# Finer waits for the first Fourier product, and another order of the normalisations

## The diff under test

In four places the order of the work or of the waits is another; no operation is added or left out.

- `dft1`, its first unit (`n` = 0): TensorE waits for each of the three folds ahead of the matmuls that use it, and for the edge row ahead of the last matmul, and no longer for all of them ahead of the first.
- `j` = 2 of `ch` 1 and 2: ScalarE and VectorE read the bank of that first unit (`side_hi`, `side_lo` of unit 0) earlier in their orders, and TensorE does down unit 5 ahead of product S1 and not behind it.
- `j` = 5 of `ch` 1 and 2, on VectorE: the second hidden sum and the normalisation 1 come ahead of the low parts of the next pair's first up-weights; the third hidden sum and the normalisation 2 come behind the low parts of the hidden layer; the next pair's corner low part (`up_corner_lo`) comes behind side unit 3.
- pair `j` = 5 of `ch` 1: TensorE does down unit 11 ahead of side unit 5.

```diff
--- before.py
+++ after.py
@@ -638,13 +638,13 @@
                     fold_hi(ch - 1, 2)
                 if p >= 2:
                     down_hi(p - 1, 1)
+                if fourier and j == 2:
+                    side_hi(ch, j, 0)
                 snapshot(p, 1)
                 act.wait_ge(x_ready, 3 * p + 1)
                 if p:
                     act.wait_ge(down_done, 12 * (p - 1) + 3)
                 relu_hi(h0h[:, first], snap[:, 0, :])
-                if fourier and j == 2:
-                    side_hi(ch, j, 0)
                 up_first_hi(p + 1)
                 if ch == 0 and 1 <= j <= 4:
                     n = j - 1
@@ -1011,12 +1011,15 @@
                     ln_stats(ch - 1, 0)
                 if fourier and j == 5:
                     ln_stats(ch - 1, 2)
+                if fourier and j == 2:
+                    side_lo(ch, j, 0)
                 hidden_lo(p, 1, h0l[:, first], snap[:, 0, :], h0h[:, first])
                 if fourier and j == 1:
                     hidden_sum(p, 2, 2, 5)
                     fold_odd(ch - 1, 1)
-                if fourier and j == 2:
-                    side_lo(ch, j, 0)
+                if fourier and j == 5:
+                    hidden_sum(p, 2, 2, 5)
+                    ln_norm(ch - 1, 1)
                 up_first_lo(p + 1)
                 if ch == 0 and 1 <= j <= 4:
                     n = j - 1
@@ -1025,27 +1028,28 @@
                 if not (fourier and j in (2, 3)):
                     side_lo(ch, j, 0)
                 side_lo(ch, j, 1)
-                if not (fourier and j == 1):
+                if not (fourier and j in (1, 5)):
                     hidden_sum(p, 2, 2, 5)
                 if fourier and j == 4:
                     ln_norm(ch - 1, 0)
-                if fourier and j == 5:
-                    ln_norm(ch - 1, 1)
                 if p == 0:
                     token_out(1, 4)
                     token_out(1, 5)
                 if fourier and j == 1:
                     fold_lo(ch - 1, 0)
-                if fourier and j == 5:
-                    ln_norm(ch - 1, 2)
                 hidden_lo(p, 2, h1l[:, p % 2, second], snap[:, 2, :], h1h[:, p % 2, second])
                 if ch and j == 0:
                     add_out(ch - 1, 0)
                 hidden_lo(p, 3, h1l[:, p % 2, first], bank[6][:, 0:HALF], h1h[:, p % 2, first])
-                up_corner_lo(p + 1)
+                if fourier and j == 5:
+                    hidden_sum(p, 3, 1, 7)
+                    ln_norm(ch - 1, 2)
+                else:
+                    up_corner_lo(p + 1)
                 if fourier and j == 1:
                     row_sum(ch - 1)
-                hidden_sum(p, 3, 1, 7)
+                if not (fourier and j == 5):
+                    hidden_sum(p, 3, 1, 7)
                 side_lo(ch, j, 2)
                 blocks = EMPTY != SIDE[ch].get(j, EMPTY) and SIDE[ch][j][3][0] == "b2"
                 if not blocks and not (fourier and j == 1):
@@ -1250,10 +1256,7 @@
             def dft1(b, n, o):
 
                 if n == 0:
-                    pe.wait_ge(el_ready, NA * (b + 1))
-                    pe.wait_ge(rl_ready, b + 1)
                     pe.wait_ge(cl_ready, 4)
-                    pe.wait_ge(zero_ready, b + 1)
                 if n in (2, 3):
                     cols = slice(HALF + (n - 2) * L, HALF + (n - 1) * L)
                     for a in range(NA):
@@ -1269,9 +1272,13 @@
                 else:
                     cols = slice(n * L, (n + 1) * L)
                     for a in range(NA):
+                        if n == 0:
+                            pe.wait_ge(el_ready, NA * b + a + 1)
                         mm3(o[:, 0:NK1], eh[b][:, a, cols], el[b][:, a, cols], c1h[:, a, 0:NK1], c1l[:, a, 0:NK1],
                             a == 0, False)
-
+                    if n == 0:
+                        pe.wait_ge(zero_ready, b + 1)
+                        pe.wait_ge(rl_ready, b + 1)
                     last = mm(o[:, 0:NK1], rhl[b][:, cols], e1r[:, 0:NK1], start=False, stop=True)
                 last.then_inc(t1_done, 1)
 
@@ -1437,6 +1444,9 @@
                     pe.wait_ge(sum_lo, 2)
                 product(p, S3, T3, bank[6], False)
                 pe.wait_ge(x_ready, 3 * p + 1)
+                behind = ch in (1, 2) and j == 2
+                if behind:
+                    down(p - 1, 5)
                 units = SIDE[ch].get(j, EMPTY)
                 for i in (1, 0):
                     if units[i]:
@@ -1446,7 +1456,8 @@
                 elif j == 0:
                     pe.wait_ge(sum_lo, 2 * event(ch, NA))
                 product(p, S1, T1, bank[7], True)
-                down(p - 1, 5)
+                if not behind:
+                    down(p - 1, 5)
                 down(p - 1, 6)
                 pe.wait_ge(snap_ready, 3 * p + 3)
                 pe.wait_ge(clo_ready, p + 1)
@@ -1464,8 +1475,12 @@
                 down(p - 1, 9)
                 side(p, 4)
                 down(p - 1, 10)
-                side(p, 5)
-                down(p - 1, 11)
+                if ch == 1 and j == 5:
+                    down(p - 1, 11)
+                    side(p, 5)
+                else:
+                    side(p, 5)
+                    down(p - 1, 11)
             for n in range(12):
                 down(NP - 1, n)
 
```

## The program it belongs to

```python
def _attn_ref(q, k, v, lam):
...
        intra = np.einsum('bhic,bhjc->bhij', qb, kb) * Dmask[None]
        intra = np.einsum('bhij,bhjd->bhid', intra, vb)
        inter = np.einsum('bhid,bhde->bhie', qb * lam_pow[None], kv_state)
        out[:, :, sl] = intra + inter
...
def _moe_ref(x, w_tok1, w_tok2, w_ch1, w_ch2):
    xt = x.transpose(0, 2, 1)
    h = np.maximum(xt @ w_tok1, 0.0) @ w_tok2
    u = x + h.transpose(0, 2, 1)
    h2 = np.maximum(u @ w_ch1, 0.0) @ w_ch2
    return (u + h2).astype(np.float32)
...
def _moe2_ref(x, w_ch1, w_ch2):
    X = np.fft.fft(x, axis=1)
    X = np.fft.fft(X, axis=2)
    mixed = np.real(X).astype(np.float32)
    u = x + mixed
    mu = np.mean(u, axis=-1, keepdims=True)
    var = np.mean((u - mu) ** 2, axis=-1, keepdims=True)
    un = (u - mu) / np.sqrt(var + 1e-06)
    ch = np.maximum(un @ w_ch1, 0.0) @ w_ch2
    return (u + ch).astype(np.float32)
...
    return _moe2_ref(x=_moe_ref(x=x, **moe_kwargs), **moe2_kwargs)
```

## Baseline

| | |
|---|---|
| median of 3 runs | 580.08 us (579.68 to 580.78) |
| the profiled execution | 580.83 us, its span 579.0 us |
| PE busy | 565.3 us (98%) |
| PE weight load busy | 501.1 us (87%) |
| DVE busy | 359.7 us (62%) |
| ACT busy | 253.2 us (44%) |
| POOL busy | 244.6 us (42%) |
| granted TensorE clock | 9 or more tenths of full speed in all 40 slices |
| chain that ended last | PE 77%, DVE 16%, issue 3%, ACT 2%, DMA 1% |

### Profiler output for the unedited kernel

One profiled execution on the slowest core, in us unless ns is written; L12 is line 12 of the kernel. 1 busy time (PEld: TensorE's weight loads), 2 busy tenths in 40 slices (PEclk: granted clock), 3 DMA queues, 4 the chain that ended last, 5 costly groups with the idle time before them and its releaser, 6 DMA issues.

```text
span 579.0 us, 9534 instructions
## 1 busy us (share of the span) xinstructions
PE 565.3 (98%) x3602; PEld 501.1 (87%) x3602; DVE 359.7 (62%) x634; ACT 253.2 (44%) x510; POOL 244.6 (42%) x241
## 2 busy tenths in 40 slices
PE   7999999999999999999989999999999999999997
PEld 6889887989898987899869978998888988989996
DVE  5676868676643895376969953769754643443333
ACT  2565434655544453334454533344453344344330
POOL 3342236366634453304767533047654333333311
PEclk9999999999999999999999999999999999999999
DMA  8980211422322120211112202111212122221142
GB/s 306 378 309 3 72 37 42 141 66 72 92 74 72 56 73 19 73 55 55 37 56 72 74 19 73 56 54 37 74 54 91 55 74 72 74 64 50 52 145 110
DMA packets 24157, 49.11 MB, mean 85 GB/s; under 512 B 2472, under 2 KB 3632, under 8 KB 24112
## 3 DMA queue, kind: packets, MB, share of 16 engines
q1 hardware_dynamic: 23520, 46.70, 23.8%
q0 software_dynamic: 448, 1.71, 1.0%
q10 hardware_dynamic: 144, 0.10, 0.1%
HBM read 45.35 MB, written 3.15 MB: 84 GB/s over the span
## 4 chain that ended last, share of the span: by engine, by line
PE 77%; DVE 16%; issue 3%; ACT 2%; DMA 1%; SPq 0%; DVEq 0%; ACTq 0%
PE banks L1095 12%; PE banks L1094 12%; PE banks L1093 12%; PE banks L1358 10%; PE banks L1360 9%; PE banks L1361 9%; DVE al L705 3%; PE banks L1172 2%; PE banks L1118 2%; PE banks L1181 2%; DVE u L875 2%; PE banks L1154 2%; DVE snap L992 1%; DVE h0l L778 1%; PE banks L1197 1%
## 5 line engine op out<-in xcount | busy, mean ns | idle before, releaser
L338 POOL TENSOR_TENSOR w2l<-raw,w2h 128x512 fp32r<-128x512 f32 x56 | 75.6, 1350 | 160.6 <-ACT w2h L453 160.6
L1358 PE MATMUL banks<-th,al 128*128 128x384 f32 x392 | 132.5, 338 | 1.2 <-DVE snap L992 0.4
L1360 PE MATMUL banks<-tl,ah 128*128 128x384 f32 x392 | 132.2, 337 | 0.0
L1361 PE MATMUL banks<-th,ah 128*128 128x384 f32 x392 | 132.0, 337 | 0.0
L453 ACT ACTIVATE snap<-banks 128x384 f32<-128x384 f32 x84 | 41.2, 491 | 137.0 <-PE banks L1361 129.8
L705 DVE TENSOR_TENSOR al<-raw,ah 128x512 fp32r<-128x512 f32 (+1 forms) x112 | 89.6, 820 | 5.0 <-ACT ah L453 3.9
L992 DVE TENSOR_TENSOR snap<-banks,snap 128x384 f32<-128x384 f32 x84 | 46.4, 552 | 65.9 <-PE banks L1361 65.5
L1358 PEld LDWEIGHTS banks<-th,al 128*128 128x128 f32 x392 | 73.6, 188 | 11.2 <-issue 3.1
L1360 PEld LDWEIGHTS banks<-tl,ah 128*128 128x128 f32 x392 | 73.5, 188 | 5.9
L1361 PEld LDWEIGHTS banks<-th,ah 128*128 128x128 f32 x392 | 73.6, 188 | 0.0
L338 POOL TENSOR_TENSOR raw<-raw 128x256 f32<-128x256 f32 x84 | 69.9, 848 | 2.2
(11 more groups left out here) (172 smaller groups left out, 890.6 us busy)
## 6 DMA issues: line engine op xcount, KB each, us to landing
raw<-w1b_dram SPq DMA_DIRECT2D x16, 512.0 KB, 3.2
raw<-w2b_dram SPq DMA_DIRECT2D x32, 256.0 KB, 3.0
raw<-w1a_dram SPq DMA_DIRECT2D x12, 512.0 KB, 3.2
raw<-w2a_dram SPq DMA_DIRECT2D x24, 256.0 KB, 3.2
kTs<-kT_dram SPq DMA_DIRECT2D x8, 384.0 KB, 6.0
qTs<-qT_dram SPq DMA_DIRECT2D x8, 384.0 KB, 7.0
kns<-kn_dram SPq DMA_DIRECT2D x8, 384.0 KB, 7.5
vns<-vn_dram SPq DMA_DIRECT2D x8, 384.0 KB, 5.4
```

Of the source, the lines that this page charges most:

```text
L338: return nc.gpsimd.tensor_tensor(o, i0, i1, ALU.subtract)
L1358: mm(o[:, 0:HALF], al[:, a, cols], th[b][:, t, k, :], start=start and k == 0, stop=False, skip_group_check=True)
L1360: mm(o[:, 0:HALF], ah[:, a, cols], tl[b][:, t, k, :], start=False, stop=False, skip_group_check=True)
L1361: last = mm(o[:, 0:HALF], ah[:, a, cols], th[b][:, t, k, :], start=False, stop=(k == 1), skip_group_check=True)
```

## Measured

Change in run time: -0.86%.

| | before | after |
|---|---|---|
| median | 580.36 us (579.68 to 580.78, 4 runs) | 575.34 us (575.03 to 576.64, 4 runs) |
| span of the profiled execution | 579.0 us | 573.3 us |

The ratio is 0.9914, with a 95% interval of 0.9901 to 0.9928: faster by 5.0 us. A second measurement of the same change, in another session, gave 575.20 us beside 581.0 us, ratio 0.99 (0.9884 to 0.9917).

A forecast was written before the change was run, and what follows sets the result against it. TensorE was taken to bound the kernel, busy for 565.3 of 579.0 us. Gains of 1.7 + 0.6 + 0.3 + 1.7 + 0.4 = 4.7 us, less 0.2 us, gave a forecast of 575.6 us, range 574.6 to 577.8 us.

The forecast's parts named there:

- only idle time of TensorE counts and that no work is saved: Whole kernel: TensorE busy 565.3 of 579.0 us, so only its vanishing idle time counts; no operation is added or removed.
- The wait of 1.7 us in front of the first Fourier product goes in full: First Fourier unit, both batches: matmuls of the first two folds take 1.13 us, longer than the 0.85 us wait; 1.7 us go.
- The 0.6 us before the second Fourier product and the 0.3 us before product S1 go: Second Fourier unit: earlier reading of the first's result saves 0.6 us; down unit 5 ahead of S1 covers 0.3 us.
- The normalising pairs give 1.7 + 0.4 us: Both normalising pairs: h1l ends about 1 us sooner, saving 1.7 us before the first transpose, 0.4 us at a hidden-sum product.
- The 0.7 us before the last transposes give nothing: First normalising pair: 0.7 us counted as nothing, since ScalarE and VectorE, leading to the next MLP's first products, would be waited for.
- A slower kernel through side unit 5 and the delayed corner part, 581.4 us: Bank 7 freed later, next MLP's first products wait: 2 us more at each of three places; slower by over 0.2%: 0.03.
- The 0.2 us taken off for waits that come up behind: Deduction of 0.2 us from the summed gain of 4.7 us, for waits that come up behind.

## Looking back

### Why the prediction was right, and which of its terms were not

The forecast was 575.6 us, within 574.6 to 577.8 us, with a chance of 0.92 for faster; the kernel took 575.34 us.

The main cause: TensorE is busy for 98% of the time and used to stand still at a few places behind VectorE, mostly behind its reading of a bank; the new order ends these readings sooner. By the starts of its matmuls TensorE gains 5.0 us, in four pairs only: 1.17 and 1.13 us in the two pairs with the first Fourier products, 0.96 and 1.75 us in the two pairs with the normalisations. The order of the normalisations alone gave 2.7 us by these starts (577.73 us where the kernel before took 580.38 us), the early reading of the first product's bank 1.7 us (579.13 us). The forecast's claim that only idle time of TensorE counts and that no work is saved held: PE's busy time is 565.3 us before and 563.9 us after.

Point by point:

- *The wait of 1.7 us in front of the first Fourier product goes in full.* It does vanish from the rows, but as a gain this step was wrong. With the finer waits alone the kernel took 580.37 us beside 580.38 us. The next down unit needs `h0l`, the low part of a hidden layer, which VectorE ends right behind the last fold, so a wait of 0.60 us came up there, and the next product went on waiting for a low part that VectorE makes later still. The forecast followed the instructions up to the start of the product and did not ask what the instruction behind it waits for. Even in the whole change the finer waits add only 0.6 us, and 1.2 us of new waiting for `h0l` stand in the changed kernel. The trace of the kernel before had the reason: `h0l` takes 1.64 us there and not the usual 0.55 us, because GpSimd works beside it. With GpSimd held back at that place the two pairs gave 1.57 us more. Together with the 0.6 us that is about what this wait cost from start to start (1.1 us, twice).
- *The 0.6 us before the second Fourier product and the 0.3 us before product S1 go.* They do, and with that part alone they were worth 1.7 us in the trace and not 0.9 us (by the medians, 579.13 us beside 580.38 us, 1.25 us, which could be 0.8 to 1.9 us). The term was under-sized, because it took the idle times as the rows give them. From matmul start to matmul start a wait costs more: 1.28 us against 0.29 us without it, that is 0.99 us, where the row says 0.88 us. A short wait is under-stated most: 0.31 us in the row of the second Fourier product cost 0.58 us with the matmul behind it.
- *The normalising pairs give 1.7 + 0.4 us.* They gave 2.7 us. `h1l` ended in time for the transposes, as forecast, and all the waits named are gone. In the second normalising pair (pair 17), where no wait took their place, 1.75 us were won where the rows counted 0.20 + 0.88 us: 0.36 and 0.99 us at these two waits from start to start, and 0.40 us at the matmuls and transposes around them, where the rows have no idle time at all. In the first one (pair 11) a new wait of 1.30 us kept it to about 1.0 us.
- *The 0.7 us before the last transposes give nothing.* Right: the wait went and one of 1.30 us for VectorE's sums came up in front of the next MLP's first product. With down unit 11 put back behind the transposes it stood as 0.57 and 0.60 us, and pair 12 started at the same time, so this edit is worth nothing.
- *A slower kernel through side unit 5 and the delayed corner part, 581.4 us.* It did not come about, but the danger was near: with the corner part delayed further, behind side unit 5, the kernel took 576.3 us although it gained 0.63 us more in front of the next MLP's first product.

So 4.7 us were summed from one term that was 1.1 us too large and two that were 0.8 and 0.6 us too small, and their errors nearly cancelled: 0.6 + 1.7 + 2.7 = 5.0 us. The 0.2 us taken off for waits that come up behind stood against new waits of 2.5 us in the rows. The total came out right partly by luck. The direction did not depend on it: the two parts that gave more than forecast would have been enough alone.

What the new waits come from was shown too. `h0l` takes 1.63 us where GpSimd has begun a subtraction just before, and 0.55 us where it is held back. A wait of GpSimd for `h0l` in the two pairs of the first Fourier products, one instruction more per batch, took the kernel from 575.34 to 573.58 us (the kernel before took 580.36 and 580.46 us beside them); with a second such wait in pair 11 it took 572.92 us, where the changed kernel took 575.20 us and the kernel before 581.0 us. This is the fastest version found. What stays open is the last 0.66 us in front of pair 12's first product (the first product of the next MLP). It fell to 0.18 us when ScalarE copied a side unit sooner, but that kernel took 573.47 us and lost the time again within three pairs; by which path was not followed to its end.

### What to carry to other kernels

Before a wait is counted as won, look for the next instruction of the same engine that waits and for what releases it: if the same engine releases both, one behind the other, only the difference is won, and an edit can be worth nothing alone and half a microsecond together with another. Take the cost of a wait from start to start of the pipelined instructions around it, not from the idle time in its row. Where an engine's operation is three times as long as its like, see which other engine began just before; holding that one back can be worth more than a new order on the slow one, which may only move the collision to another operation or another pair.

### What the runs showed of the hardware

- An operation of VectorE with both inputs in SBUF was held up by the operation of GpSimd that had begun before it, and ended only after it (`h0l` each time 0.41 to 0.42 us after, in 15 cases of the changed kernel): `h0l` 1.63 us against 0.55 us, `al` of 128 x 256 1.37 us against 0.41 us, two subtractions of a fold 2.36 us against 0.75 us. The one that began first was not slowed: `h0l`, begun 0.06 us ahead of GpSimd, took 0.56 us, and the 0.41 us of `al` began 0.37 us ahead. Operations with one input in a bank were not stretched: the hidden sums, begun 25 times inside an operation of GpSimd, took 0.54 to 0.56 us.
- A wait of TensorE cost more than the idle time in its row: 0.99 us from start to start where the row says 0.88 us, and 0.58 us with the matmul behind it where the row says 0.31 us.
- The start of the up-projection, behind an attention stage that is equal in all kernels here, lay between 86.45 and 89.41 us in the 13 traces. Spans of two single traces are therefore no measure of a change of 1 us, while steps between starts of the same matmuls repeated within 0.03 us.
